# Attention probabilities turned by VectorE instead of TensorE, with GpSimd taking two of VectorE's steps

## The edit

In the first tile nothing changes. For the units of the later tiles (u from 16 to 63, 48 units) TensorE no longer transposes. VectorE does it with eight transpositions of 32 queries by 32 keys over the 4 blocks each, from `prob` to a new SBUF tile `pt_turned`; only the eight pairs of chunk and keys with unmasked entries are done, the rest of `pt_turned` is zeroed once by GpSimd. GpSimd also takes from VectorE the normalisation of those units (from u = 17) and the low part of the transposed probabilities. ScalarE makes the high part as before, from SBUF instead of PSUM. On TensorE the scores of the next unit then stand directly behind the `up` group.

```diff
+TURNED = 2 * HEADS
+TURNS = ((0, 0), (0, 1), (1, 0), (1, 1), (1, 2), (2, 0), (2, 2), (2, 3))
+        pt_turned = at("pt_turned", 0, [P, BLOCKS, QB])
 # GpSimd
+            def lo_pt(u, e):
+                pool.wait_ge(pt_hi_done, pv_count(u))
+                nc.gpsimd.tensor_tensor(pt_parts[:, e, :, 1, :], pt_turned[:, :, :],
+                                        pt_parts[:, e, :, 0, :].bitcast(F32), ALU.subtract).then_inc(pt_lo_done, 1)
+            def tile(t, attention):
+                for c in range(HEADS):
+                    u = (t + 1) * HEADS + c
+                    more = attention == 2 or c < HEADS - 2
+                    if more:
+                        lo_v(u + 2, c + 2)
+                    lo_pt(u, c % 2)
+                    if more:
+                        pool.wait_ge(pt_lo_done, pv_count(u))
+                        lo_kq(u + 2, c + 2)
+                        pool.wait_ge(k_lo_done, kq_count(u + 2))
+                    if attention == 2 or c < HEADS - 1:
+                        normalise(u + 1, (c + 1) % 2, prob)
+            pool.wait_ge(w_lo_done, W1_UNITS)
+            nc.gpsimd.memset(pt_turned[:, :, :], 0.0).then_inc(turned_cleared, 1)
             with pool.Fori(1, TILES - 2) as t:
-                for c in range(HEADS):
-                    lo_unit((t + 1) * HEADS + (c + 2), c + 2)
-            for c in range(HEADS - 2):
-                lo_unit((TILES - 1) * HEADS + c + 2, c + 2)
+                tile(t, 2)
+            tile(TILES - 2, 1)
 # TensorE
-                    if attention:
+                    if first:
                         transpose_probs(u)
-                        if attention == 2 or c < HEADS - 1:
-                            score(u + 1, (c + 1) % 2)
+                    if attention == 2 or (attention and c < HEADS - 1):
+                        score(u + 1, (c + 1) % 2)
 # ScalarE
-            def split_pt(u, e):
+            def split_pt(u, e, first_tile):
                 act.wait_ge(transposed, u + 1)
                 act.wait_ge(mixed, u - 1)
-                nc.scalar.activation(pt_parts[:, e, :, 0, :], pt_ps[:, 0:TOK].rearrange("p (b q) -> p b q", b=BLOCKS),
-                                     ACT.Copy).then_inc(pt_hi_done, 1)
+                src = pt_ps[:, 0:TOK].rearrange("p (b q) -> p b q", b=BLOCKS) if first_tile else pt_turned[:, :, :]
+                nc.scalar.activation(pt_parts[:, e, :, 0, :], src, ACT.Copy).then_inc(pt_hi_done, 1)
 # VectorE
+            def turn_probs(u):
+                dve.wait_ge(prob_done, u + 1)
+                dve.wait_ge(pt_lo_done, pv_count(u, 1))
+                if u == TURNED:
+                    dve.wait_ge(turned_cleared, 1)
+                for chunk, keys in TURNS:
+                    q, k = slice(CHUNK * chunk, CHUNK * (chunk + 1)), slice(CHUNK * keys, CHUNK * (keys + 1))
+                    last = nc.vector.transpose(pt_turned[k, :, q], prob[q, :, k])
+                last.then_inc(transposed, 1)
 # VectorE, tile()
-                    if attention:
+                    if first:
                         split_pt(u, c % 2)
 ...
-                    if more:
+                    if more and u + 1 < TURNED + 1:
                         normalise(u + 1, (c + 1) % 2)
+                    elif more:
+                        invert_sums(u + 1, (c + 1) % 2)
                     lo_g(t, 2 * c + 1)
+                    if more and u + 1 >= TURNED:
+                        turn_probs(u + 1)
                     if attention and c % 2:
                         split_x_pair(u, c, x_at)
```

More of the change, by code:

```diff
@@ L210, in attention_mlp_kernel @@
         v_lo_done = sem("v_lo_done")
+        turned_cleared = sem("turned_cleared")
         pt_hi_done = sem("pt_hi_done")
@@ L716, in lo_w, with normalise @@
                                         ALU.subtract).then_inc(w_lo_done, 1)
-            def normalise(u):
-                buf = prob_early[u % 3]
+            def normalise(u, b, buf):
                 pool.wait_ge(inv_done, u + 1)
-                nc.gpsimd.tensor_tensor(buf[:, :, :], buf[:, :, :], inverses(u % 2), ALU.mult).then_inc(prob_done, 1)
+                nc.gpsimd.tensor_tensor(buf[:, :, :], buf[:, :, :], inverses(b), ALU.mult).then_inc(prob_done, 1)
             for u in range(HEADS + 1):
-                normalise(u)
+                normalise(u, u % 2, prob_early[u % 3])
                 for n in w_in_prologue(u):
@@ L1224, in tile @@
                         hi_v(u + 2, 3)
-                    split_pt(u, c % 2)
+                    split_pt(u, c % 2, first)
                     hi_g(t, 2 * c, first)
```

## The computation

```python
for c in range(24):                       # 768 positions, chunks of 32
    k_full = concat([mem_k, k[:, :, l_start:r_end]], axis=2)   # 16 before, 8 after
    v_full = concat([mem_v, v[:, :, l_start:r_end]], axis=2)
    scores = scale * matmul(q_c, k_full.T); scores -= scores.max(-1)
    a = exp(scores); a = a / (a.sum(-1) + 1e-9)
    out[:, :, c_start:c_end] = matmul(a, v_full)
# x = out as (3072, 512)
h = x @ w_in; x = (max(h, 0) + alpha * min(h, 0)) @ w_out    # 512 -> 2048 -> 512
y = ((x @ w_a) * (x @ w_b)) @ w_out2                         # 512 -> 1536 -> 512
```

## The kernel as it stood

| what | value |
|---|---|
| median of 3 runs | 1150.74 us (1150.09 to 1150.9) |
| span of the profiled execution | 1147.5 us |
| TensorE (PE) busy | 1142.6 us, 100% |
| VectorE (DVE) busy | 830.0 us, 72% |
| ScalarE (ACT) busy | 638.5 us, 56% |
| GpSimd (POOL) busy | 258.1 us, 22% |
| chain that ended last | PE 98%, POOL 1% |

### One profiled run, no edit

The page is one execution under the profiler, slowest core; times in us unless marked ns, Lnnn a source line. Parts: engine busy times, 40 slices in busy tenths (PEclk is TensorE's granted clock), DMA queues, the critical chain, the costliest instruction groups (busy, mean ns, idle before and its releaser), DMA issues.

```text
span 1147.5 us, 18750 instructions
## 1 busy us (share of the span) xinstructions
PE 1142.6 (100%) x6199; PEld 1043.7 (91%) x6199; DVE 830.0 (72%) x1874; ACT 638.5 (56%) x1502; POOL 258.1 (22%) x236
## 2 busy tenths in 40 slices
PE   9999999999999999999999999999999999999998
PEld 7999999999999999999999888888888888888887
DVE  6887777777777777777544688999566898566675
ACT  7876556555555565555344565665444565444453
POOL 6996333333333333332045000000000000000000
PEclk9999999999999999999999999999999999999999
DMA  8353112112121121120200645667312168312054
GB/s 290 126 186 112 63 63 89 62 62 89 62 89 62 62 89 62 62 90 21 102 33 10 241 167 190 225 229 274 128 37 75 37 211 276 118 37 74 1 185 164
DMA packets 35799, 130.72 MB, mean 114 GB/s; under 512 B 3472, under 2 KB 7952, under 8 KB 33424
## 3 DMA queue, kind: packets, MB, share of 16 engines
q1 hardware_dynamic: 34528, 128.14, 32.5%
q10 hardware_dynamic: 1200, 1.70, 0.4%
HBM read 106.24 MB, written 23.59 MB: 113 GB/s over the span
## 4 chain that ended last, share of the span: by engine, by line
PE 98%; POOL 1%; DVE 0%; ACT 0%; issue 0%; DVEq 0%
PE bank L781 16%; PE bank L783 15%; PE bank L782 15%; PE bank L787 10%; PE bank L789 10%; PE bank L788 10%; PE pair_ps L787 5%; PE pair_ps L788 5%; PE pair_ps L789 5%; PE pair_ps L801 2%; PE pair_ps L872 2%; PE bank L846 2%; POOL w_first L715 0%; PE bank L809 0%; PE bank L860 0%; PE pair_ps L833 0%
## 5 line engine op out<-in xcount | busy, mean ns | idle before, releaser
L1558 DVE SCALAR_TENSOR_TENSOR g_raw<-g_neg,al,bank 128x384 f32<-128x384 f32 x128 | 78.6, 614 | 127.0 <-ACT g_neg L1185 123.9
L1185 ACT ACTIVATE g_neg<-bank 128x384 f32<-128x384 f32 x128 | 62.9, 491 | 122.4 <-PE bank L783 121.9
L788 PE MATMUL bank<-yc,ws 128*128 128x512 f32 x324 | 126.0, 389 | 0.0
L787 PE MATMUL bank<-yc,ws 128*128 128x512 f32 x324 | 126.0, 389 | 0.0
L789 PE MATMUL bank<-yc,ws 128*128 128x512 f32 x324 | 126.0, 389 | 0.0
L1155 ACT ACTIVATE prob<-prob,neg_max 96x128 f32<-96x128 f32 x220 | 85.6, 391 | 63.4 <-DVE neg_max L1499 63.3
L1363 ACT ACTIVATE p_split<-p_all 128x512 fp32r<-128x512 f32 x126 | 77.2, 630 | 53.1 <-PE bank L789 39.3
L691 POOL TENSOR_TENSOR v_parts<-u_raw,v_parts 128x256 fp32r<-128x256 f32 x53 | 40.0, 755 | 281.1 <-ACT v_parts L1125 281.1
L1193 ACT ACTIVATE g_hi<-g_raw 128x384 fp32r<-128x384 f32 x128 | 67.2, 525 | 50.0 <-DVE g_raw L1558 48.8
L1779 DVE TENSOR_TENSOR p_split<-p_all,p_split 128x512 fp32r<-128x512 f32 x126 | 85.2, 688 | 12.8 <-ACT p_split L1363 12.5
L781 PE MATMUL bank<-x_hi,w_first 128*128 (+1 forms) x256 | 86.9, 340 | 0.3 <-POOL w_first L715 0.3
(11 more groups left out here) (191 smaller groups left out, 3125.9 us busy)
## 6 DMA issues: line engine op xcount, KB each, us to landing
wo_parts<-wo_dram SPq DMA_DIRECT2D x42, 768.0 KB, 4.8
u_raw<-units SPq DMA_DIRECT2D x53, 576.0 KB, 3.6
wr<-w_ab SPq DMA_DIRECT2D x18, 1024.0 KB, 4.8
wo_dram<-wo_stage SPq DMA_DIRECT2D x14, 768.0 KB, 8.6
y_dram<-y_stage SPq DMA_DIRECT2D x6, 768.0 KB, 4.6
out<-o_stage SPq DMA_DIRECT2D x9, 512.0 KB, 4.7
y_stage<-w SPq DMA_DIRECT2D x16, 256.0 KB, 3.1
wr<-y_dram SPq DMA_DIRECT2D x8, 512.0 KB, 5.4
```

The source lines that it names most:

```text
L787: nc.tensor.matmul(out_ap, w_hi, m_hi, start=first, stop=False, skip_group_check=True)
L788: nc.tensor.matmul(out_ap, w_hi, m_lo, start=False, stop=False, skip_group_check=True)
L1185: nc.scalar.activation(g_neg[:, :], up_bank(first_tile, j)[:, 0:TOK], ACT.Relu, scale=-1.0).then_inc(neg_part, 1)
L1558: nc.vector.scalar_tensor_tensor(out=g_raw[:, :], in0=g_neg[:, :], scalar=al[:, j:j + 1], in1=up_bank(first_tile, j)[:, 0:TOK], op0=ALU.mu ...
```

## Expected

The prediction took TensorE to bound the kernel, busy 100% of the span. From 1150.7 us it took 13.4 us for the transpositions, giving 1137.3, and added 0.7 for start-up and stray waits: 1138 us, range 1135 to 1146.

## Timing with the edit

The edit cost 2.8% of the run time.

The changed kernel took 1182.26 us (1181.9 to 1183.14) against 1150.41 us: a ratio of 1.0278, 95% interval 1.0264 to 1.0293. That is 32 us slower, where 13 us faster were forecast. The profiled execution spans 1180.6 us, 33.1 us more than before.

What follows compares the result with a forecast made beforehand.

Steps and rivals of the forecast that it cites:

- what TensorE gains: On TensorE, four transpositions leave each unit of the later tiles: 0.28 us a unit, 48 units, 13.4 us saved.
- What is added lies on a side path: The new work on VectorE, ScalarE and GpSimd ends by about 249.7, before the product with the values at 250.8.
- no new wait on TensorE: TensorE was expected to wait no more than before, or slightly in units with the extra split of x.
- the transpositions: On VectorE, eight a unit take 1.6 to 2.3 us, ending between 247.5 and 248.1, about when its next bend starts.
- sheds a normalisation: VectorE gives its normalisation to GpSimd, which takes 1.04 us for it; VectorE also sheds a low part.
- The rival explanation: Put up for the follow-up runs: VectorE and GpSimd disturb each other, and VectorE's stretched subtractions are the loss; no chance given.
- The strongest way to the other side: Transpositions at 0.55 us, 4.4 us for eight, make VectorE the longer engine by 0.3 us a unit; near 1165 us.

## Review

### Why the prediction was wrong

**The main cause of the 32 us.** VectorE's queue, its waits included, became longer than TensorE's. In the changed kernel VectorE needed 9.81 us a unit, TensorE 9.31 us without the transpositions, and TensorE waits for VectorE's maximum and for its low part of x. The decisive run: with VectorE's low part of x moved ahead of the transpositions and four of the eight transpositions left out, which spares VectorE 1.25 us a unit, the kernel took 1136.2 us; with all eight in that order it took 1168.7 us. So 32.6 us hang on the length of VectorE's queue. Another 13.5 us hang on its order: in the order of the change the kernel took 1182.3 us, as the last low part of x of a tile stood behind the transpositions and TensorE paused 2.2 to 2.7 us at the head of each of six tiles and ran the next 3.7 us at a granted clock of 0.54 to 0.62. The two add up to the 46 us between 1136.2 and 1182.3, and less the 14 us by which 1136.2 lies under the kernel before they are the 32 us; how much the order would cost with a short queue was not tried.

**Right: what TensorE gains.** The prediction took 0.28 us a unit, 48 times, 13.4 us, off TensorE. With half the transpositions left out a tile of eight units is 2.32 us shorter than before, 0.29 us a unit, and the kernel 1.24% faster (0.9876, 0.9860 to 0.9893).

**Wrong: "What is added lies on a side path", and "no new wait on TensorE".** This is the step that failed. The prediction followed one result, the turned probabilities, to one deadline, the product with the values, and found 1 us to spare. It never added up VectorE's unit: of the 9.59 us, VectorE sat idle for about 2.5 us (14.7 us for ScalarE and 5.0 us for TensorE in a tile of eight units), and that room, with what the two moved steps gave back, was filled and overrun. In program order everything behind the transpositions is late with them: the bend, the next maximum, on which the product waits since both use the same PSUM banks, and in each second unit the low part of x. None of these three was on the prediction's list of deadlines except the bend, and that one it found met "about" in time. The one deadline that it checked was kept: in the unit read in the trace after, the turned probabilities were ready 0.6 us before the product started, and the product waited for the maximum.

**Put at nothing: that GpSimd's operations hold VectorE's.** An estimate from the busy times shows that the transpositions alone need not have overfilled VectorE. It was busy 55.5 us in a tile before; less 8 x 1.07 us for the two steps taken off (from start to start), plus 8 x 2.50 us of transpositions, that is 66.9 us, beside the 74.4 us that TensorE took for a tile in the run with four transpositions. Measured were 74.0 us. The 7 us between are about what the stretched subtractions add: 16 in a tile, 1.06 us on average instead of 0.55, 8.2 us. On top of that come VectorE's waits for ScalarE, 0.3 us a unit. No run kept all eight transpositions with the stretches gone, so how much of the 32.6 us each part makes is open.

**Mis-sized: the transpositions.** Estimated at 1.6 to 2.3 us for eight, they took 2.50 us, 0.31 us from one to the next, although they work on 32 of the 128 lanes. They were to start 2.1 us after the second bend of the unit and started 2.4 us after it. Together they ended 4.9 us after that bend, where 3.7 to 4.3 us were forecast and the next bend used to start at 4.2.

**Wrong: that VectorE "sheds a normalisation".** It shed the instruction and not the time. VectorE has to wait for the normalised probabilities before it turns them. The subtraction that it does meanwhile took 1.28 us instead of 0.55, ending some 0.4 us after GpSimd's normalisation. With the normalisation back on VectorE, and the low part of x ahead, the kernel took 1149.4 us instead of 1168.7 us: 19.3 us that the move itself cost, about 0.40 us a unit. The other move, the low part of the turned probabilities, was not tried alone; with both moves undone in the order of the change the kernel was slower, 1206.0 against 1182.3 us, so this one probably helped; that is argued, not shown.

**The rival explanation, that the loss is what VectorE and GpSimd do to each other,** holds only as a part. With the normalisation alone moved to GpSimd and the transpositions on TensorE, the subtraction stretched to the same 1.28 us, and the kernel took 1151.2 us, 0.12% more than before: VectorE's idle time took it up. On the full queue a stretch costs something: with the low part of x ahead and GpSimd's operations on keys and queries cut to one column, the kernel took 1159.9 instead of 1168.7 us, 8.9 of the 23 us by which the subtractions shrank (0.48 us, 48 times). Whether the queue would be full at all without the stretches is what stays open.

**The strongest way to the other side** that the prediction named was the right one: VectorE becomes the longer engine of each unit. It was given a price of 0.55 us a transposition; 0.31 us was enough, because the stretched subtractions and the waits, which it did not count, took the rest of the room. The chance of 0.10 for slower was too small for a mechanism whose room had not been counted.

### What to carry to other kernels

Before work is moved to an engine that is 72% busy on average, add up that engine's own period beside the bottleneck's, its waits for others and the time included by which operations on other engines hold its own, and list everything that stands behind the new work in program order, above all at the seams between tiles. A step moved to another engine can give the first engine nothing if that must wait for the result next. A bad order can be mended by a swap, an overfull queue cannot.

### What the runs showed of the hardware

- A subtraction of VectorE with both inputs in SBUF is held while a GpSimd operation runs: 0.55 us alone, 1.28 us beside the normalisation and 1.55 us beside an operation on 512 elements, each time ending some 0.4 us after GpSimd's. VectorE's transpositions (2.50 us for eight) and its operations with an input in PSUM (0.68 us for the masked scores) kept their times beside GpSimd. GpSimd is held in turn: its low part of the values took 0.74 us, and 1.15 us where VectorE's low part of x ran beside it; a one-column operation took 0.65 us beside a subtraction of VectorE. The Trainium skill, SBUF — State Buffer, section "Who interferes with whom", says that a VectorE instruction with two SBUF inputs contends with a GpSimd instruction that reads SBUF, and one with at most one SBUF input, outside the 2-port performance modes, does not; these traces agree.
- A transposition of 32 lanes by 128 elements took 0.30 us, about as much as another operation of 128 elements on 96 lanes (0.28 us): working on a third of the lanes made it no shorter.
- After an idle time of 2.7 us TensorE's granted clock was 0.54 on average for 3.7 us, near the lower of its two levels, 1.2 GHz of 2.4, and behind the other five pauses of 2.2 to 2.7 us it was 0.55 to 0.62. With waits of at most 0.7 us inside the units, in the run with the low part of x ahead, it was 1.00 over the whole span. The Trainium skill, TensorE: Matmul & The Clock Gate, section "What's actually happening", gives 1.2 GHz for an idle TensorE and 2.4 GHz for a busy one; the matmuls here, 0.32 us apart behind the pause and 0.17 us elsewhere, agree with these two levels.
